# Side work of the first product's blocks: a new order on ScalarE and VectorE, later stores of C12, some low halves on Pool

**Trace summary.** The page is one execution under the profiler, slowest core; times in us unless marked ns, Lnnn a source line. Parts: engine busy times, 40 slices in busy tenths (PEclk is TensorE's granted clock), DMA queues, the critical chain, the costliest instruction groups (busy, mean ns, idle before and its releaser), DMA issues.

```text
span 1572.2 us, 25723 instructions
## 1 busy us (share of the span) xinstructions
PE 1553.5 (99%) x9054; PEld 1532.7 (97%) x9054; DVE 1171.2 (74%) x1899; ACT 886.5 (56%) x1734; POOL 258.6 (16%) x372
## 2 busy tenths in 40 slices
PE   9999999999999999999999999999999999999999
PEld 7999999999999999999999999999999999999999
DVE  7676877667877987877879776667667986876874
ACT  6887787777776654443445654444456643443442
POOL 7765574720210000000000000110100000000000
PEclk9999999999999999999999999999999999999999
DMA  9386777867557744344264543553548646245231
GB/s 292 129 273 205 234 242 237 267 235 262 206 185 236 230 161 148 94 161 156 91 196 135 214 164 134 199 180 144 186 167 290 199 149 195 78 139 186 84 123 41
DMA packets 183040, 284.82 MB, mean 181 GB/s; under 512 B 17536, under 2 KB 158848, under 8 KB 182912
## 3 DMA queue, kind: packets, MB, share of 16 engines
q1 hardware_dynamic: 182912, 283.19, 54.0%
HBM read 168.82 MB, written 114.29 MB: 180 GB/s over the span
## 4 chain that ended last, share of the span: by engine, by line
PE 87%; ACT 5%; DVE 4%; issue 2%; DMA 1%; SPq 0%; DVEq 0%; ACTq 0%
PE bank L999 43%; PE bank L1022 23%; PE bank L867 15%; PE bank L821 2%; PE bank L834 1%; DMA f_raw<-moe_w_out 1%; ACT prob L1084 1%; PE bank L856 1%; PE bank L859 1%; PE bank L858 1%; PE bank L857 1%; DVE b L1523 1%; DVE w_lo L1591 0%; ACT w_hi L1205 0%; ACT u L1333 0%
## 5 line engine op out<-in xcount | busy, mean ns | idle before, releaser
L999 PE MATMUL bank<-gf,f_hi 128*128 128x384 f32 x2688 | 685.1, 335 | 2.9 <-DVE gf L1530 2.5
L999 PEld LDWEIGHTS bank<-gf,f_hi 128*128 128x128 f32 x2688 | 487.1, 188 | 4.2 <-issue 3.1
L1022 PE MATMUL bank<-xf,w_hi 128*128 128x384 f32 x1792 | 458.4, 337 | 7.8 <-DVE c_st L1728 5.3
L999 PE MATMUL bank<-gf,f_lo 128*128 128x384 f32 x1344 | 450.6, 335 | 0.0
L1163 ACT ACTIVATE gf<-b 128x768 fp32r<-128x768 f32 x336 | 278.3, 845 | 264.7 <-PE bank L999 169.6
L1530 DVE TENSOR_TENSOR gf<-b,gf 128x768 fp32r<-128x768 f32 x336 | 314.6, 952 | 43.7 <-ACT gf L1163 43.7
L1022 PEld LDWEIGHTS bank<-xf,w_hi 128*128 128x128 f32 x1792 | 324.5, 189 | 11.3 <-DVE c_st L1728 6.6
L1022 PE MATMUL bank<-xf,w_lo 128*128 128x384 f32 x896 | 301.0, 336 | 0.0
L999 PEld LDWEIGHTS bank<-gf,f_lo 128*128 128x128 f32 x1344 | 253.2, 188 | 0.0
L1523 DVE TENSOR_TENSOR b<-b,b 128x768 f32<-128x768 f32 x192 | 181.9, 951 | 0.0
L867 PE MATMUL bank<-x_hi,wi_hi 128*128 128x384 f32 x496 | 168.9, 341 | 0.5 <-DVE g_st L1615 0.5
(11 more groups left out here) (121 smaller groups left out, 1726.9 us busy)
## 6 DMA issues: line engine op xcount, KB each, us to landing
b<-g_dram SPq DMA_DIRECT2D x192, 384.0 KB, 4.4
g_dram<-c_st SPq DMA_DIRECT2D x256, 192.0 KB, 1.9
g_dram<-g_st SPq DMA_DIRECT2D x128, 192.0 KB, 2.8
s_dram<-su_s SPq DMA_DIRECT2D x20, 512.0 KB, 4.7
k_raw<-k SPq DMA_DIRECT2D x32, 288.0 KB, 4.3
q_sb<-q SPq DMA_DIRECT2D x48, 192.0 KB, 2.7
y_dram<-o_st SPq DMA_DIRECT2D x48, 192.0 KB, 1.9
x_raw<-y_dram SPq DMA_DIRECT2D x24, 384.0 KB, 5.1
```

What stands on the lines that cost most here:

```text
L999: last = mm(dst[:, 0:H], w[:, 2 * i + kt, cols], x[:, half, kt, :], start=q_ < 3 and i == 0 and kt == 0 and h == 0, stop=q_ >= 4 and i == ...
L1022: last = mm(dst[:, 0:H], w[:, form, cols], x[:, half, kt, :], start=i < 3 and kt == 0 and h == 0, stop=i >= 4 and kt == 1 and h == 2, skip ...
```

**Starting point.**

| | before |
|---|---|
| median of 3 runs | 1573.4 us (1573.17 to 1574.16) |
| the profiled execution's own time | 1574.05 us |
| its span in the trace | 1572.2 us |
| TensorE matmul busy | 1553.5 us (99%) |
| VectorE busy | 1171.2 us (74%) |
| ScalarE busy | 886.5 us (56%) |
| Pool busy | 258.6 us (16%) |
| TensorE idle ahead of the matmuls of the first products' blocks (both layers) | 7.8 us |

**Reference program.**

```python
# q, k, v: (8, 8, 576, 64); pool = 8
k_p = k.reshape(B, H, 72, 8, D).mean(axis=3); v_p = v.reshape(B, H, 72, 8, D).mean(axis=3)
attn = softmax(D ** -0.5 * q @ k_p.T) ; x = (attn @ v_p) laid out as (4608, 512)
# layer 0: w_in (512, 2048), w_out (2048, 512)
h = x @ w_in
g = np.where(h >= 1, h, np.where(h <= -1, 0.0, (h + 1) ** 2 / 4))
x = g @ w_out
# layer 1: the same shapes, g = max(h, 0) ** 2
```

**Modification.** In the blocks of layer 0's first product, ScalarE and VectorE get their own table of side work (`first_aside`). The low halves of weight tiles 4 to 7 and of forms 0 to 2 are made by Pool. C12 of a pair of columns is stored after the next pair's loads are issued. Four more of the weights' sums (24, not 20) are made in the slots of the stage before, one every 4 slots instead of every 5, so none is left in the stage.

```diff
-    EARLY_SUMS, SUMS = 2 * JP + 4, 4 * JP
+    EARLY_SUMS, SUMS = 3 * JP, 4 * JP
-    SUMS_FROM, SUMS_EACH = 14, 5
+    POOL_TILES, POOL_FORMS = 4, 3
+    SUMS_FROM, SUMS_EACH = 14, 4
 # SyncE, pairs(layer, n): behind the loads of the pair, ahead of its stores
+                if layer == 0 and n > N0[0]:
+                    for m in (n - 2, n - 1):
+                        store_c(0, m, 1, c12_ready, quad(0, m) + 1)
...
-                for m in (n, n + 1):
-                    store_c(layer, m, 1, c12_ready, quad(layer, m) + 1)
+                if layer:
+                    for m in (n, n + 1):
+                        store_c(1, m, 1, c12_ready, quad(1, m) + 1)
 # Pool, behind its slots
+            def tile_low(p):
+                for part, cols in enumerate((slice(0, 3), slice(3, 7))):
+                    pool.wait_ge(w_hi_ready, 2 * p + part + 1)
+                    pool.tensor_tensor(w_lo[p][:, cols, :], w_raw[p][:, cols, :], w_hi[p][:, cols, :].bitcast(F32),
+                                       ALU.subtract).then_inc(split_by_gpsimd, 1)
+            def form_low(f, i):
+                rows = slice(2 * i, 2 * i + 2)
+                pool.wait_ge(f_hi_ready, 4 * f + i + 1)
+                pool.tensor_tensor(f_lo[f][:, rows, :], f_raw[f][:, rows, :], f_hi[f][:, rows, :].bitcast(F32),
+                                   ALU.subtract).then_inc(split_by_gpsimd, 1)
+            for p in range(POOL_TILES, JP):
+                tile_low(p)
+            for f in range(POOL_FORMS):
+                for i in range(4):
+                    form_low(f, i)
 # ScalarE (for layer 0; before: tiles at 0A, 0C, 2A, 2B, tokens at 2C, 6A, 6B, 6C of columns 0 to 7;
 #          blocks at 2A and 6A, forms 0 to 3 at 0A, 4 to 7 at 0B, 8 to 11 at 2B of columns 8 to 15)
+            def first_aside(n, place):
+                s, p = divmod(n, JP)
+                at_ = f"{p}{place}"
+                if s == BEGIN[0]:
+                    for i in {"2A": (0,), "4A": (1, 2), "6A": (3, 4, 5)}.get(at_, ()):
+                        tokens2_high(0, s + 1, i)
+                    for one in {"0A": (4, 5), "2A": (6,), "4A": (7,)}.get(at_, ()):
+                        w_high(0, one, 0)
+                        w_high(0, one, 1)
+                else:
+                    if at_ == "0A":
+                        tokens2_high(0, s, 6)
+                    for one in {"4A": (0, 1), "6A": (2, 3)}.get(at_, ()):
+                        block_high(one)
+                    for one in {"0B": (0, 1), "2A": (2, 3, 4, 5, 6, 7), "4A": (8, 9, 10), "6A": (11,)}.get(at_, ()):
+                        form_high(0, one // 4, one % 4)
 # VectorE (before: tile lows at 0B, 0D, 2B, 4A, form lows at 0C, 0D, 2A, 2B, 4B, 4C)
+            def first_aside(n, place):
+                s, p = divmod(n, JP)
+                at_ = f"{p}{place}"
+                if s == BEGIN[0]:
+                    tokens(0, s + 1, {"2A": ((0, 1),), "2B": ((0, 2),), "4A": ((0, 3), (1, 0)), "4B": ((1, 1),),
+                                      "6A": ((0, 4), (1, 2)), "6B": ((1, 3),)}.get(at_, ()))
+                else:
+                    tokens(0, s, {"0A": ((1, 4),), "0B": ((1, 5), (1, 6))}.get(at_, ()))
+                    for one in {"4B": (0,), "6A": (1,), "6B": (2,)}.get(at_, ()):
+                        block_low(one)
+                    for one in {"6A": (4,), "6B": (5,)}.get(at_, ()):
+                        block_sum(one)
...
                 if layer == 0:
                     clip12(JPS - 2)
                     clip12(JPS - 1)
+                    block_low(3)
-                    if r + 2 < ALL and unit(n + 2)[2] in ((2, 4) if r + 2 < UNITS else (1, 2, 3, 4)):
+                    if r + 2 < ALL and unit(n + 2)[2] in ((2, 4) if layer and r + 2 < UNITS else (1, 2, 3, 4)):
```

More of the change, by code:

```diff
@@ L160, in attention_then_two_ffns @@
         weight_in = [sem(f"weight_in{j}") for j in range(NF)]
-        wi_hi_ready, wi_ready = sem("wi_hi_ready"), sem("wi_ready")
+        wi_hi_ready, split_by_gpsimd = sem("wi_hi_ready"), sem("split_by_gpsimd")
         wi_ready_first = sem("wi_ready_first")
@@ L340, in x_loads, with on_pool, formed_by_pool @@
             return 16 * (begun(layer, s) + 1)
+        def on_pool(layer, p):
+            return layer == 0 and p >= POOL_TILES
+        def formed_by_pool(layer, f):
+            return layer == 0 and f < POOL_FORMS
         def c22_count(n):
@@ L348, in sums_in @@
         def sums_in(layer, n):
-            first, each, u0, u1 = ((N0[0], 2, EARLY_SUMS, 3 * JP), (JP, 4, 3 * JP, SUMS))[layer]
-            return [u for u in range(u0, u1) if n == first + each * (u - u0)]
+            return [u for u in range(EARLY_SUMS, SUMS) if layer and n == JP + 4 * (u - EARLY_SUMS)]
         def unit(n):
@@ L364, in sum_count @@
             s, r = divmod(n, UNITS)
-            first = {1: 0, 3: 4, 2: 8, 4: 12} if s % SUPERS == 0 else {1: 0, 2: 4, 3: 8, 4: 12}
+            first = {1: 0, 3: 4, 2: 8, 4: 12} if s == SUPERS else {1: 0, 2: 4, 3: 8, 4: 12}
             return 16 * s + first[r // 4] + r % 4 + 1
@@ L613, in last_forms @@
                         load_b(layer * SUPERS, "21")
+                if layer == 0:
+                    for m in (JPS - 2, JPS - 1):
+                        store_c(0, m, 1, c12_ready, quad(0, m) + 1)
             load_k(0)
@@ L709, in weights_low @@
                 pool.tensor_tensor(wi_lo[j][:, :], wi_raw[j][:, :], wi_hi[j][:, :].bitcast(F32), ALU.subtract)\
-                    .then_inc(wi_ready, 1)
+                    .then_inc(split_by_gpsimd, 1)
             def sums(u):
@@ L795, in _ @@
                 slot(g)
-            for u in range(EARLY_SUMS, SUMS):
+            def tile_low(p):
[13 more added lines that the diff above has]
+                    form_low(f, i)
+            for u in range(3 * JP, SUMS):
                 late_sums(u)
@@ L876, in first_weights @@
                 else:
-                    pe.wait_ge(wi_ready, n - WI_DVE)
+                    pe.wait_ge(split_by_gpsimd, n - WI_DVE)
             def hidden(g):
@@ L981, in form_ready @@
             def form_ready(layer, f, i):
-                pe.wait_ge(f_ready, 28 * layer + 4 * f + i + 1)
+                if formed_by_pool(layer, f):
+                    pe.wait_ge(split_by_gpsimd, NF - WI_DVE + 2 * (JP - POOL_TILES) + 4 * f + i + 1)
+                else:
+                    pe.wait_ge(f_ready, 4 * (f + (7 * layer - POOL_FORMS)) + i + 1)
             def block_unit(n, m):
@@ L1030, in tile_ready @@
                 if i == 0:
-                    if made < JP:
-                        pe.wait_ge(w_ready, 2 * (layer * JP + made) + 2)
+                    if on_pool(layer, made) and made < JP:
+                        pe.wait_ge(split_by_gpsimd, NF - WI_DVE + 2 * (made - POOL_TILES) + 2)
+                    elif made < JP:
+                        pe.wait_ge(w_ready, 2 * (layer * POOL_TILES + made) + 2)
                     if made < 2 and layer == 0:
@@ L1350, in z12 @@
                 copy(z[:, :], z[:, :], ACT.Square).then_inc(z12_ready, 1)
+            def first_aside(n, place):
[14 more added lines that the diff above has]
+                        form_high(0, one // 4, one % 4)
             def aside(layer, n, place):
+                if layer == 0:
+                    return first_aside(n, place)
                 s, p = divmod(n, JP)
@@ L1356, in aside @@
                 if s == BEGIN[layer]:
[L1357 to L1360, removed]
+                    for one in {"0B": (4,), "0C": (5,), "2A": (6,), "2B": (7,)}.get(at_, ()):
+                        w_high(1, one, 0)
+                        w_high(1, one, 1)
                     order = {"2C": (0,), "6A": (1, 2, 3), "6B": (4,), "6C": (5, 6)}
@@ L1747, in clip12 @@
                     .then_inc(c12_ready, 1)
-            def aside(layer, n, place):
+            def first_aside(n, place):
                 s, p = divmod(n, JP)
                 at_ = f"{p}{place}"
[L1753 to L1766, removed]
@@ new lines, in aside @@
+            def aside(n, place):
+                s, p = divmod(n, JP)
+                at_ = f"{p}{place}"
+                if s == 0:
+                    for part in {"0B": (6, 7), "0D": (8, 9), "2B": (10, 11), "4A": (12, 13),
+                                 "4B": (14, 15)}.get(at_, ()):
+                        w_low(1, part // 2, part % 2)
+                    tokens(1, 1, {"2D": ((0, 1),), "4C": ((0, 2),), "4D": ((0, 3),), "6A": ((1, 0),),
+                                  "6B": ((1, 1), (1, 2)), "6C": ((0, 4), (1, 3)), "6D": ((1, 4),)}.get(at_, ()))
+                if s == 1 and at_ == "0A":
+                    tokens(1, 1, ((1, 5), (1, 6)))
+                if 0 < s and s + 1 < SUPERS:
+                    tokens(1, s + 1, {"2B": ((0, 1), (0, 2)), "2C": ((0, 3),), "4A": ((1, 0),),
+                                      "4B": ((1, 1), (1, 2)), "4C": ((0, 4),), "4D": ((1, 3),), "6B": ((1, 4),),
```

(23 more changed lines are left out.)

**Outcome.** Run time stayed within half a per cent, up by 0.19%.

The changed kernel takes 1576.41 us (median of 20 runs, 1574.03 to 1578.61) against 1573.41 us for the kernel before (20 runs, 1571.86 to 1575.03): a ratio of 1.0019, 95% interval 1.0012 to 1.0026. It is 3 us slower, where 8 us less were forecast. The prediction was 1565.4 us.

A forecast was written before the change was run, and what follows sets the result against it. TensorE (99% busy) was taken to set the time almost everywhere. About two thirds of its 13.8 us loss, 9 us, would return, less 1 us given back: 1573.4 - 8 = 1565.4 us, range 1557.5 to 1572.5.

The forecast's parts named there:

- the stage's stall would go: At 463 us ScalarE stands behind four form halves not landed (5.69 us), TensorE idles 3.05 us; most of this goes.
- the later stores only help: On the load queue in the first product's blocks: C12 stores no longer hold the loads back; no cost was given.
- two thirds of 13.8 us come back, 9 us: TensorE's loss from 460 and 510 us: 80 matmuls, 13.8 us (7.8 idle, 6 slower matmuls); about 9 us return.
- 17 us less work for VectorE: First product's blocks: VectorE loses 8.9 us of tile lows and 8.2 us of forms, letting clips come earlier.
- Pool needs 8 us for a tile and 59 us in all: First product's blocks: 13,312 elements a partition on Pool, at 1.14 us per 256: 8 us a tile's low half, 59 us.
- The risk named for the other side: Tiles 4 to 7 just behind need, TensorE waits some 2 us each, runs slow after: 1581 us; slower given 0.10.
- 1 us for Pool and VectorE slowing each other: First product's blocks: 1 us of the 9 us gain is given back where Pool and VectorE slow each other.

**Why the kernel became slower and not faster.**

**Main cause.** The stores of the last two C12 tiles were moved behind 16 loads on SyncE's queue, and ScalarE may not fill the sixth buffer of the second product's input before these stores have landed. TensorE stood for 13.1 us, and each of its next matmuls took longer until 528 us. With only these two stores put ahead of the loads the kernel took 1562.6 us, with all C12 stores at the old place 1561.1 us, against 1576.4 us for the change and 1573.4 us for the kernel before. The move of the stores alone, on the kernel before, cost 12.4 us; taking it out of the change gives back 15.3 us. Everything else in the change is worth 11.8 us (1572.91 to 1561.09 us).

**That the stage's stall would go: right, and undersized.** The prediction read the wait at 463 us as ScalarE standing in order behind forms that had not landed, and expected most of it to go. From 460 to 485 us TensorE did 145 matmuls where 97 were done before, and the second product started at 500.6 us instead of 513.0 us, 12.4 us earlier. The new order does most of it: with nothing on Pool and the stores at their old place the kernel took 1565.4 us, 7.2 us less than before, while Pool's part with the old order gave nothing (1572.7 against 1572.6 us).

**That the later stores only help: wrong, and this is the step that failed.** The prediction gave the stores the credit of no longer holding the loads back and put their price at nothing. It did not ask who waits for the stores; ScalarE did, for 16.0 us, and the price was 15.3 us of the kernel's time. The credit was real in the old order: with the stores alone moved, ScalarE's wait for the forms' load fell from 5.7 to 2.3 us and the second product started 2.5 us earlier. In the new order it was worth nothing: with all C12 stores back at their old place TensorE never waited in the stage, and the second product started at 500.4 us, against 500.6 us with the late stores.

**That two thirds of 13.8 us come back, 9 us: nearly right for the rest of the change, but from other places.** The sum added up what TensorE lost in two stretches, 460 to 485 us and 510 to 535 us. Without the move of the stores the change gave 11.8 us. The first stretch went from 97 to 146 matmuls, some 8.4 us at 0.172 us each. The second gave nothing: it held 113 matmuls before and 113 then, with idle times of 2.5 us before and 3.4 us then. What made up for it lay in stretches that the sum left out: over the whole stage, 384 to 510 us, 655 matmuls became 729, so 25 of these 74, some 4.3 us, were won outside the first stretch. That the total came out near the forecast is in part luck.

**Where the gain went in the change.** TensorE's first matmul behind ScalarE's wait for the stores came at 525.34 us before and at 523.28 us after, so 12.4 us won in the stage became 2.1 us at this point. It was not a fixed time that stood in the way: with the C12 stores at their old place this wait ended at 507.4 us, 15.9 us earlier than in the kernel before. The late stores took back what the stage had won.

**The last 3 us.** When ScalarE's wait is over, VectorE has its work for the second product piled up (24.9 of 25 us busy from 535 us) and TensorE waits a second time, 1.9 or 2.6 us, after a restart in a stretch with a granted clock of 0.60. Of the 2.9 us between a faster and a slower profile of the same kernel, 1.3 us are there before the second product starts (501.98 against 500.64 us). Behind it the slower one had its last stores issued later and a second drop of the clock, to 0.83, and did 10 matmuls fewer from 500 to 550 us: 10 x 0.172 = 1.7 us. That most executions lose their time in these two places is argued from two profiles, not shown.

**17 us less work for VectorE: the size was right, the worth depends on place.** VectorE's low halves fell as forecast (the tiles' from 13.3 to 4.3 us, the forms' from 18.5 to 10.7 us), but the tiles' lows on Pool give nothing (1566.2 against 1565.4 us with nothing on Pool) and the forms' lows, in the second half of the stage, give some 5 us. With these on Pool too TensorE starts the second product at 500.4 us, not at 503.3 us, which is 2.9 us of them; that the rest comes from VectorE starting on the second product 5 us earlier is likely, not shown.

**That Pool needs 8 us for a tile and 59 us in all: too much.** A tile took 4.2 us, and all low halves 33.4 us (16.8 + 16.6). The price, 1.14 us for 256 elements, was the mean of four operations of which one took 1.59 us; the same operation took 0.74 us in its median over the trace of the kernel before, and 1792 / 256 x 0.74 = 5.2 us would have been close. The risk named for the other side, tiles 4 to 7 late from Pool, did not happen: in the profiled execution TensorE waited for nothing in the stage.

**1 us for Pool and VectorE slowing each other: right in kind; VectorE lost more.** In the change one group of clips (of C22), which reads two SBUF tiles, has a mean of 901 ns instead of 584 ns, 16 x 0.32 = 5.1 us of VectorE, in a stage where TensorE did not wait for it. What that cost the kernel was not measured apart. With all forms on Pool, the two operations of the saturated stretch go from 0.95 us to means of 1.33 and 1.42 us, 25 x 0.37 + 14 x 0.46 = 15.7 us of delay for 16 x 0.69 = 11 us of work taken away; the difference, 4.7 us, is about what the kernel lost (1566.0 against 1561.1 us). That the two sizes agree is no proof, since only a part of VectorE's delay need reach TensorE.

**What stays open.** What sets the last 3.2 us for which TensorE waits for VectorE's sum in the best kernel (1561.1 us): with one block sum moved out of VectorE's full stretch the wait was still 3.2 us, and the kernel took 1562.7 us, a difference within the two intervals. Which of ScalarE's and VectorE's new orders does the work was not separated. The early sums alone do nothing on the kernel before (1572.2 against 1572.9 us), but were never taken out of the better version.

**What to carry to other kernels.**

Before a store is moved back in an in-order queue, list every wait on its semaphore, on all engines, and the time each ends; a buffer that shares memory with the stored tile is the one that is easily missed. When a stage is to end earlier, follow each wait behind it to what ends it, and check that this moves earlier too: here the same change that ended the stage 12.4 us earlier put the stores behind 16 loads. When lost time is added up over stretches, ask for each stretch which part of the change acts there; in one of the two stretches of this sum none did. Give work to Pool only where VectorE has slack, and price it with what it holds up: 0.69 us taken from a saturated VectorE cost it about 1 us.

**What the runs showed of the hardware.**

- An operation of VectorE with two SBUF inputs waits while an operation of Pool runs, and goes on when it ends: 0.95 us became 2.05 us beside Pool operations of about 1.35 us, and one clip of 0.55 us took 2.67 us while Pool made a tile's low half. Operations of VectorE with one input in PSUM kept their time (0.54 us). The Trainium skill says this in "SBUF — State Buffer", section "SBUF: two separate sides": the port pair that GpSimd shares with VectorE is an exclusive lock, held for the whole instruction. The trace agrees, with these numbers.
- After a stop of 13.1 us TensorE does three matmuls in 0.96 us instead of 0.52 us, for about 5 us (to 528 us): the lower of its two clock levels, 1.2 GHz against 2.4 GHz. The granted clock over 520 to 530 us, which holds both levels, is 0.60. Short idle times can be followed by the same: in the kernel before, after 1.07 and 1.46 us of idle, the lower level lasted from 525.3 to 531.2 us (0.73 over 520 to 530 us), and in the slower profile of the change it followed an idle time of 2.58 us (0.83 over 540 to 550 us). In the faster profile an idle time of 1.89 us at the same place was followed by the full clock (1.00).
- The last C12 stores, 192 KB each, issued behind 16 loads, landed 6 to 7 us after their issue, with the DMA engines' share at 1.03 from 510 to 520 us; the median over all C12, C21, C22 and C11 stores is 1.9 us. A store at the end of a burst of loads pays twice: for the issues ahead of it and for the transfers ahead of it.
